# Turned points kept in DRAM for four chunks only; the other chunks split on GpSimd and turned by a transposing transfer during the steady part

**Profiler page.** The page is one execution under the profiler, slowest core; times in us unless marked ns, Lnnn a source line. Parts: engine busy times, 40 slices in busy tenths (PEclk is TensorE's granted clock), DMA queues, the critical chain, the costliest instruction groups (busy, mean ns, idle before and its releaser), DMA issues.

```text
span 1025.2 us, 27211 instructions
## 1 busy us (share of the span) xinstructions
PE 962.1 (94%) x6388; PEld 498.0 (49%) x6388; DVE 749.2 (73%) x2205; ACT 659.0 (64%) x1606; POOL 203.7 (20%) x437
## 2 busy tenths in 40 slices
PE   7676777999999999999999999999999999999796
PEld 5553333555555555555555555555555555555343
DVE  5676856688787787887877878878778788787563
ACT  5555544667666766676666666766666667666553
POOL 6770011111111211111112111111121111111100
PEclk9789989999999999999999999999999999999999
DMA  9999930111101101111011011110110111101000
GB/s 344 385 403 305 261 75 19 48 28 29 47 25 41 35 25 47 28 28 48 25 41 35 25 47 29 27 48 25 41 35 25 47 29 27 49 25 31 22 15 22
DMA packets 67272, 74.13 MB, mean 72 GB/s; under 512 B 33470, under 2 KB 55782, under 8 KB 65881
## 3 DMA queue, kind: packets, MB, share of 16 engines
q1 hardware_dynamic: 67225, 73.55, 23.9%
HBM read 40.81 MB, written 23.55 MB: 63 GB/s over the span
## 4 chain that ended last, share of the span: by engine, by line
PE 87%; DMA 5%; DVE 3%; issue 2%; ACT 2%; SPq 0%; ACTq 0%; DVEq 0%
PE y L1414 46%; PE up L1440 24%; PE up L1427 7%; DMA GW<-in_x 4%; PE y L1494 2%; PE TB L1456 1%; PE TB L1480 1%; PE SM L1468 1%; DMA E4T<-E 1%; PE up L1269 1%; DVE hlo L969 1%; DVE GW L944 1%; PE y L1302 1%; PE TB L1252 0%; PE SM L1488 0%
## 5 line engine op out<-in xcount | busy, mean ns | idle before, releaser
L969 DVE SCALAR_TENSOR_TENSOR hlo<-up,hhi 128x500 f16<-128x500 f32 x736 | 493.9, 671 | 180.6 <-ACT hhi L678 174.6
L678 ACT ACTIVATE hhi<-up 128x500 f16<-128x500 f32 x736 | 430.3, 586 | 212.3 <-PE up L1440 130.2
L1440 PE MATMUL up<-ytb,W1B 128*128 (+1 forms) x1104 | 274.9, 379 | 11.4 <-issue 11.1
L1414 PE MATMUL y<-hhi,W2A 128*128 128x500 f16 x736 | 216.1, 375 | 3.3 <-DVE hlo L969 3.1
L1414 PE MATMUL y<-hhi,GW 128*128 128x500 f16 x736 | 215.8, 375 | 0.4 <-DVE hlo L969 0.4
L1440 PEld LDWEIGHTS up<-ytb,W1B 128*128 x1104 | 108.3, 98 | 146.8 <-issue 37.2
L1427 PE MATMUL up<-E4T,GW 128*128 (+1 forms) x368 | 138.5, 379 | 0.0
L1414 PE MATMUL y<-hlo,W2A 128*128 128x500 f16 x368 | 138.0, 375 | 0.0
L1414 PE MATMUL y<-hlo,GW 128*128 128x500 f16 x368 | 137.6, 374 | 0.0
L1414 PEld LDWEIGHTS y<-hhi,W2A 128*128 x736 | 68.5, 97 | 71.9 <-issue 18.8
L1414 PEld LDWEIGHTS y<-hhi,GW 128*128 x736 | 66.4, 97 | 59.8 <-issue 9.3
(11 more groups left out here) (176 smaller groups left out, 996.9 us busy)
## 6 DMA issues: line engine op xcount, KB each, us to landing
xth<-x_turned SPq DMA_DIRECT2D x46, 250.0 KB, 2.8
out<-yout SPq DMA_DIRECT2D x46, 250.0 KB
GW<-in_x SPq DMA_DIRECT2D x10, 1024.0 KB, 10.2
x_turned<-GW SPq DMA_DIRECT2D x10, 1000.0 KB, 9.5
wraw<-in_moe_w SPq DMA_DIRECT2D x16, 512.0 KB, 10.7
W1B<-in_moe_w SPq DMA_DIRECT2D x8, 512.0 KB, 11.3
spare<-in_moe_w SPq DMA_DIRECT2D x4, 512.0 KB, 7.4
GW<-GW SPq DMA_DIRECT2D x8, 256.0 KB, 8.8
```

What stands on the lines that cost most here:

```text
L678: nc.scalar.activation(hhi[:, (u % UP) * CT:(u % UP + 1) * CT], ups[u % UP][:, 0:CT], ACT.Relu).then_inc(s["hi_done"], 1)
L969: nc.vector.scalar_tensor_tensor(hlo[:, o:o + CT], ups[u % UP][:, 0:CT], 0.0, hhi[:, o:o + CT], ALU.max, ALU.subtract).then_inc(s["lo_done ...
L1414: ins = mm(y[:, 0:CT], W[:, bass.ds(woff + (fb * 2 * C + o), C)], h[:, k * CT:(k + 1) * CT], start=opens and fb == 0 and n == 0, stop=fb = ...
L1440: ins = mm(ups[k][:, 0:CT], W1B[:, bass.ds(woff + (wl * F + fb * P), P)], ytb[:, bass.ds(yoff + yl * CW, CT)], start=n == 0, stop=n == 2)
```

**Old kernel.**

| quantity | value |
|---|---|
| median time | 1032.28 us |
| profiled execution, its own time | 1027.04 us |
| its span in the trace | 1025.2 us |
| PE / DVE / ACT / POOL busy | 94% / 73% / 64% / 20% |
| HBM read / written | 40.81 MB / 23.55 MB |
| step of the steady part, PE busy | 179.94 of 180.00 us from 220 to 400 us |
| last mixing of points (setup) begins | 89.79 us |
| chain: share of PE / DMA / DVE | 87% / 5% / 3% |

**Computes.**

```python
def mab(q, kv):                       # scale = 1/sqrt(128)
    s = scale * (q @ kv.transpose(0, 2, 1)); s = s - s.max(-1, keepdims=True)
    a = np.exp(s); a /= a.sum(-1, keepdims=True) + 1e-09
    return a @ kv
h = mab(I, x)                         # x (2, 11456, 128), I (2, 32, 128): needs all points
x = mab(x, h).reshape(22912, 128)
# layer one: argmax over 8 experts of cosine(x, emb) / tau, gate = softmax there
out[mask] = gate_w[mask, None] * (np.maximum(x[mask] @ w1[e], 0.0) @ w2[e])   # w1 (8,128,1024), w2 (8,1024,128)
# layer two: the same on layer one's result, logits x @ w_gate + modality_bias[modality_id], its own w1, w2
```

**Patch.**

`x_turned` holds the first quad alone (four chunks); the eleven other stores are gone, and with them ScalarE's waits for them (it waits for the scores of the quad that held the slot instead). Chunks 4 to 45 are read again from `x` in the steady part, scaled and split by three GpSimd operations on 125x512 elements, and turned by a transposing transfer of 1024 columns. Layer one's raw first weights get six places instead of four (two of them the buffers of the attention weights), and the order of the late setup transfers is changed.

```diff
-        xth = sb("xth", [P, 2 * CT + 4], f16)
-        pex = sb("pex", [P, 2, CT])
-        pexT = sb("pexT", [TQ, 2, TJ * P])
+        xth = sb("xth", [P, 2 * TJ * P], f16)
+        xraw = sb("xraw", [P, TJ, C])
+        xs = sb("xs", [P, 2, TJ, C], f16)
+        weights = [sb(n, [P, F]) for n in ("pex", "pexT")]
...
+            return (*(a[:, :].bitcast(f32) for a in halves), stage[:, 0, :], stage[:, 1, :],
+                    weights[0][:, :], weights[1][:, :])[e % 6]
...
             for q in range(NQ):
-                gs = CHUNKS[q]
-                sp.wait_ge(s["lo_ready"], gs[-1] + 1)
-                sp.dma_start(XTD[q, :, 0:len(gs) * 2 * CT],
-                             xT[:, q % XT_N * STREAMS:q % XT_N * STREAMS + len(gs), :].rearrange("p g n -> p (g n)")
-                             ).then_inc(s[f"x_stored{q % XT_N}"], 16)
+                if q == 1:
+                    sp.wait_ge(s["lo_ready"], STREAMS)
+                    sp.dma_start(XTD, xT[:, 0:STREAMS, :].rearrange("p g n -> p (g n)")).then_inc(s["x_stored"], 16)
...
+            def load_raw(g):
+                if g > STREAMS:
+                    sp.wait_ge(s["x_split"], 3 * (g - STREAMS))
+                sp.dma_start(xraw[0:TQ, :, :].rearrange("p j c -> p (j c)"), points_of(xf, g, 0, TQ)).then_inc(
+                    s["x_raw_loaded"], 16)
+
+            def turn_points(g):
+                sp.wait_ge(s["x_split"], 3 * (g - STREAMS) + 3)
+                sp.wait_ge(s["chunk_scores"], g)
+                sp.dma_start_transpose(xth[:, :].rearrange("c (n q) -> c n q", q=P),
+                                       xs[:, :, :, :].rearrange("q h j c -> q (h j c)")).then_inc(s["x_turned"], 16)
...
             def sp_step(c):
                 l2, l1, ry, rx, xq = parts(c)
+                if xq and c >= 0:
+                    turn_points(c + 4)
+                    if c + 5 < NCH:
+                        load_raw(c + 5)
                 if rx:
                     turn(c + 3)
-                if xq:
-                    if c > -4:
-                        sp.wait_ge(s["chunk_scores"], c + 4)
+                if xq and c < 0:
                     load(c + 4)
...
+                if e == 4:
+                    sp.wait_ge(s["p_transposed"], NQ)
+                if e == 5:
+                    sp.wait_ge(s["mixed_in"], NQ)
+                if e >= 6:
+                    sp.wait_ge(s["g_product"], 2 * (e - 5))
...
             load_w2b(2)
             load_w2b(3)
+            load_w1a(4)
+            load_w1a(5)
             turn(0)
-            sp.wait_ge(s["chunk_scores"], 1)
             load(1)
-            load_w1a(4)
+            load_w1a(6)
             load_w2b(4)
-            load_w1a(5)
-            load_w1a(6)
+            load_w1a(7)
             load_w2b(5)
             copy_group(0)
-            load_w1a(7)
             load_w2b(6)
             copy_group(1)
+            load(2)
             load_w2b(7)
-            sp.wait_ge(s["chunk_scores"], 2)
-            load(2)
+            turn(1)
             copy_group(2)
-            turn(1)
             copy_group(3)
...
             def gp_step(c):
                 l2, l1, ry, rx, xq = parts(c)
                 p, t = c + 3, c + 1
+                if xq and not (isinstance(c, int) and c < 0):
+                    hi, lo = xs[0:TQ, 0, :, :], xs[0:TQ, 1, :, :]
+                    hold(gp, "x_raw_loaded", 16 * c + 16)
+                    nc.gpsimd.tensor_scalar(xraw[0:TQ, :, :], xraw[0:TQ, :, :], S_X, None, ALU.mult).then_inc(
+                        s["x_split"], 1)
+                    gp.wait_ge(s["x_split"], 3 * c + 1)
+                    hold(gp, "x_turned", 16 * c + 16)
+                    nc.gpsimd.tensor_copy(hi, xraw[0:TQ, :, :]).then_inc(s["x_split"], 1)
+                    gp.wait_ge(s["x_split"], 3 * c + 2)
+                    nc.gpsimd.tensor_tensor(lo, xraw[0:TQ, :, :], hi, ALU.subtract).then_inc(s["x_split"], 1)
...
                 if q >= XT_N:
-                    act.wait_ge(s[f"x_stored{q % XT_N}"], 16 * (q // XT_N))
+                    act.wait_ge(s["scores_done"], q - XT_N + 1)
...
-                            o = xl * CT + j * TQ
+                            o = xl * CT + j * TQ if early else (xl * TJ + j) * P
```

More of the change, by code:

```diff
@@ L109, in attention_two_moe_kernel @@
         stage, w2s = wraw[:, 0:2, :], wraw[:, 2:4, :]
-        xth = sb("xth", [P, 2 * CT + 4], f16)
-        pex = sb("pex", [P, 2, CT])
-        pexT = sb("pexT", [TQ, 2, TJ * P])
+        xth = sb("xth", [P, 2 * TJ * P], f16)
+        xraw = sb("xraw", [P, TJ, C])
+        xs = sb("xs", [P, 2, TJ, C], f16)
+        weights = [sb(n, [P, F]) for n in ("pex", "pexT")]
+        pex = weights[0][:, :].rearrange("p (k n) -> p k n", k=2)[:, :, 0:CT]
+        pexT = weights[1][0:TQ, :].rearrange("p (k n) -> p k n", k=2)
         hacc = sb("hacc", [P, NB, C + 1])
@@ L127, in attention_two_moe_kernel @@
         HT16 = sb("HT16", [P, 2, NB * M], f16)
-        XTD = nc.dram_tensor("x_turned", (NQ, P, STREAMS * 2 * CT), f16, kind="Internal").ap()
+        XTD = nc.dram_tensor("x_turned", (P, STREAMS * 2 * CT), f16, kind="Internal").ap()
         ident = sb("ident", [P, P])
@@ L202, in attention_two_moe_kernel @@
             "up_done hi_done lo_done pass_done ranks_spread input_kept masked "
-            "chunk_loaded chunk_scores chunk_max chunk_dif chunk_exp "
+            "chunk_loaded x_raw_loaded x_split x_turned chunk_scores chunk_max chunk_dif chunk_exp "
             "e4_hi_ready e4_ready e4t_ready "
@@ L213, in attention_two_moe_kernel @@
         names += [f"{w}_loaded{e}" for w in ("w1a", "w2b") for e in range(NE)]
-        names += [f"x_loaded{k}" for k in range(XR_N)] + [f"x_stored{k}" for k in range(XT_N)]
+        names += [f"x_loaded{k}" for k in range(XR_N)] + ["x_stored"]
         s = {n: sem(n) for n in names}
@@ L244, in w1a_raw @@
         def w1a_raw(e):
-            return (*(a[:, :].bitcast(f32) for a in halves), stage[:, 0, :], stage[:, 1, :])[e % 4]
+            return (*(a[:, :].bitcast(f32) for a in halves), stage[:, 0, :], stage[:, 1, :],
+                    weights[0][:, :], weights[1][:, :])[e % 6]
         def w2b_raw(e):
@@ L256, in attention_two_moe_kernel @@
         PE_EARLY = {7: (0,), 9: (5,), 12: (8,)}
-        ACT_FILL = {-2: {0: (4,), NF + 4: (8,), NF + 5: (11,)}, -1: {NF + 1: (4,), NF + 4: (8,), NF + 5: (11,)}}
+        ACT_FILL = {-2: {NF + 1: (4,), NF + 4: (8,), NF + 5: (11,)}, -1: {NF + 1: (4,), NF + 4: (8,), NF + 5: (11,)}}
         DVE_FILL = {NF: (1,), NF + 1: (2, 3), NF + 2: (4, 5, 6), NF + 3: (7,), NF + 4: (8, 9), NF + 5: (10,),
@@ L386, in load @@
             def load(g):
-                q, k = quad_of(g)
-                sp.dma_start(xth[:, 0:2 * CT], XTD[q, :, k * 2 * CT:(k + 1) * 2 * CT]).then_inc(s["chunk_loaded"], 16)
+                if g >= 1:
+                    sp.wait_ge(s["chunk_scores"], g)
+                sp.dma_start(xth[:, 0:2 * CT], XTD[:, g * 2 * CT:(g + 1) * 2 * CT]).then_inc(s["chunk_loaded"], 16)
+            def load_raw(g):
[5 more added lines that the diff above has]
+                sp.wait_ge(s["x_split"], 3 * (g - STREAMS) + 3)
+                sp.wait_ge(s["chunk_scores"], g)
+                sp.dma_start_transpose(xth[:, :].rearrange("c (n q) -> c n q", q=P),
+                                       xs[:, :, :, :].rearrange("q h j c -> q (h j c)")).then_inc(s["x_turned"], 16)
             def loadm(g):
@@ L424, in load_w1a @@
                     sp.wait_ge(s["w_lo_ready"], e + 3)
-                if e >= 4:
-                    sp.wait_ge(s["g_product"], 2 * (e - 3))
+                if e == 4:
[4 more added lines that the diff above has]
+                    sp.wait_ge(s["g_product"], 2 * (e - 5))
                 sp.dma_start(w1a_raw(e), w1a[e, :, :]).then_inc(s[f"w1a_loaded{e}"], 16)
@@ L449, in repeat_second @@
                 sp.dma_start(G[0:P // 2, NE * F:GSZ], G[P // 2:P, NE * F:GSZ]).then_inc(s["g_repeated"], 16)
-            sp.wait_ge(s["x_stored0"], 16)
+            sp.sem_inc(s["x_turned"], 16)
+            sp.wait_ge(s["x_stored"], 16)
             load(0)
+            load_raw(STREAMS)
             load_w1a(0)
@@ L458, in _ @@
             load_w1a(3)
-            for slot in range(XT_N):
-                sp.wait_ge(s[f"x_stored{slot}"], 16 * len(range(slot, NQ, XT_N)))
             load_w2b(2)
             load_w2b(3)
+            load_w1a(4)
+            load_w1a(5)
             turn(0)
-            sp.wait_ge(s["chunk_scores"], 1)
             load(1)
-            load_w1a(4)
+            load_w1a(6)
             load_w2b(4)
-            load_w1a(5)
-            load_w1a(6)
+            load_w1a(7)
             load_w2b(5)
             copy_group(0)
-            load_w1a(7)
             load_w2b(6)
             copy_group(1)
+            load(2)
             load_w2b(7)
-            sp.wait_ge(s["chunk_scores"], 2)
-            load(2)
+            turn(1)
             copy_group(2)
-            turn(1)
```

(20 more changed lines are left out.)

**Estimate beforehand.** The prediction took transfers to bound the setup's pass over the points and TensorE to fill the steady part. From 1032.3 us it took 17 for the pass and 4 for the transposing transfer, giving 1011 us, range 1002 to 1022.

**Effect.** The kernel now needs 0.57% less time.

| kernel | median | lowest to highest | ratio to before, 95% interval |
|---|---|---|---|
| before | 1032.55 us | 1028.43 to 1035.91 | |
| after | 1026.32 us | 1021.69 to 1031.09 | 0.9943 [0.9921, 0.9965] |

The change saves 6.2 us (1032.55 - 1026.32); 21 us were forecast. The profiled executions are closer together than the medians (spans 1025.2 and 1023.8 us): the profiled execution of before, 1027.04 us, happened to be quicker than every one of its twelve timed runs.

The account below looks back on a forecast made before the run.

Parts of the forecast that it names:

- The transfers did bound the pass before: Setup pass over the points, 0 to 80 us: DMA share 0.98 to 1.03, TensorE busy only 28 of each 40 us.
- The pass would then end near 73 us: Setup pass over the points: with the stores gone it should end near 73 us rather than 90, 17 us gained.
- 28 us of transfer less: Setup stores: about 10.8 MB removed, at some 375 GB/s about 28 us of transfer, not all of it won.
- 4 us from sending the second transposing transfer of E4 ahead of two copy groups: End of the setup: the chain waits 9.26 us for this transfer; moving it ahead takes 4 us back.
- 0 us for the steady part: 42 steady steps: GpSimd has room, the larger transposing transfer has over 4 us of slack, so 0 us added.
- 3 us of new GpSimd work into a step: Each of 42 steady steps: GpSimd gets perhaps 3 us more work, an estimate, which it has room for.
- 2.4 us of issue: Each steady step: SyncE issues a transposing transfer of twice the size, about 2.4 us against 1.20 us.

**Why the forecast was right in direction and three times too large.**

**The cause.** The change removes eleven stores, 10.8 MB, from a setup pass over the points that waited for its transfers. With the stores alone dropped from the kernel before, the time fell to 0.9951 of it [0.9929, 0.9973], about as much as with the whole change (0.9943 [0.9921, 0.9965]); with the stores put back into the changed kernel it was 1.001. The gain is 6 us and not the 21 forecast because the pass at once met its next limit: its last matmul (the "last mixing") starts at 90.6 us before, and at 90.6, 90.0, 89.2 and 89.1 us in four traces with the changed pass.

**The transfers did bound the pass before: right.** Letting VectorE do its weight split one quad later changed nothing in the kernel before (1.0 [0.998, 1.0021]); in the changed kernel it gave 0.9905 in place of 0.9943, about 4 us, with intervals that just overlap. Clear of noise is the larger pair: with that edit, GpSimd's weight scaling dropped and the one store that stayed sent a turn earlier, the changed kernel took 1019.09 us (0.9875 [0.9854, 0.9896]) against 1025.99 beside it; the same kernel with the eleven stores put back took 1032.66 us (1.0013).

**The pass would then end near 73 us: wrong, and the failed step.** The forecast took a floor from busy time (TensorE 64 us, GpSimd 57 us) and a few us for dependencies. It passed over that a quad goes through TensorE, ScalarE and VectorE in turn, with few buffers between, and that VectorE and GpSimd hold each other up on the way. What holds the pass after is seen in the timeline of the changed kernel:

```profile
48.37 1.04 POOL L563 CAST W2A<-W1B 128x1024 f16<-128x1024 f32 x1
49.42 1.08 ACT L657 ACTIVATE W1B<-wraw 128x1024 f16<-128x1024 f32 x1
49.49 2.14 POOL L565 TENSOR_TENSOR W2A<-W1B,W2A 128x1024 f16<-128x1024 f32 x1
50.53 2.19 DVE L855 SCALAR_TENSOR_TENSOR W1B<-wraw,W1B 128x1024 f16<-128x1024 f32 x1 [0.16 <-ACT W1B L657]
51.60 3.74 POOL L561 TENSOR_SCALAR W1B<-W1B 128x1024 f32<-128x1024 f32 x1
55.41 1.04 POOL L563 CAST W2A<-W1B 128x1024 f16<-128x1024 f32 x1
56.45 1.07 ACT L657 ACTIVATE W1B<-wraw 128x1024 f16<-128x1024 f32 x1
```

A quad takes 7.03 us here (49.42 to 56.45), and one matrix on GpSimd takes 55.41 - 48.37 = 7.04 us: the two run in step, and they hold each other up. VectorE's low half starts at 50.53 while GpSimd's subtraction runs until 51.63, and ends 1.09 us after that, though such an instruction takes 1.20 us where nothing disturbs it; the GpSimd scaling that starts at 51.60 takes 3.74 us where others take 2.77. Without the GpSimd scaling the low halves' median fell from 1740 to 1226 ns. With 32 of 1024 columns of VectorE's split computed, the last mixing still came only at 85.2 us: a split that takes 0.17 us by itself took 1.04 to 1.70 us as long as GpSimd was at work.

This hold-up is the smaller part: a matrix on GpSimd takes 6.07 us in the run with 32 columns, and 7.04 here. GpSimd's weight splits are over at 71.7 us, and the last three rounds still take 6.7, 6.1 and 4.4 us (the transfers are full again there, DMA share 1.05 from 72 to 90 us, but no engine waits for a load of points). Over the whole pass there are eleven rounds from the first quad's maximum at 13.1 us to the last one's at 86.8, 6.7 us each on average (4.4 to 9.3); 3.8 us later comes the last mixing, at 90.6 and not 73. Before the change the same eleven rounds took 6.8 us each: the limit by transfers and the limit by rounds lay close together.

The Trainium skill, page "SBUF — State Buffer", section "Who interferes with whom", states that VectorE with two SBUF inputs contends with a GpSimd instruction that reads SBUF, and that the shared pair is an exclusive lock in which the later one blocks. The trace agrees: the low half has two SBUF inputs, started second, and ran as if it had waited until 51.63 us. Beside GpSimd's scaling the lock does not last for the whole instruction: with 32 columns a low half that started at 62.15 us ended at 63.21, while a scaling begun at 62.12 ran until 64.91. The split of the points, which reads PSUM and one SBUF input, kept its length (672 ns on average in after, 673 before).

**28 us of transfer less: right in amount, not won.** HBM writes fell by 10.75 MB. No run shows how early the transfers alone would let the pass end: the earliest last mixing measured is 83.0 us, with the three edits together. The shorter the pass's own chain, the more the stores cost: two pairs of kernels that differ by the eleven stores and their waits alone are about 9 us apart (1.001 and 0.9921, the first quad's store sent early in both) and, with the chain shortened, 13.6 us (1032.66 and 1019.09).

**4 us from sending the second transposing transfer of E4 ahead of two copy groups: wrong.** With that one transfer put back behind the copies the kernel took 1025.04 us (0.9934), no slower. Before, the chain of waits named that transfer (9.26 us), but the products' copies landed no earlier (SyncE's queue waited 8.4 us for them, until 131.88 us); in the changed kernel the chain has `DMA GW<-GW` for 7.59 us in its place.

**0 us for the steady part: right.** GpSimd's busy time from 220 to 400 us rose from 30.50 to 63.20 us and TensorE's stayed at 179.9 of 180. With the stores put back and the steady change kept, the kernel took 1.001 of before. The forecast had put 3 us of new GpSimd work into a step; it is 1.50 + 0.61 + 1.16 = 3.3 us. The transfer of twice the size was put at 2.4 us of issue and took 1.23.

**What the forecast did not count.** The change also moved the one store that stayed from the first turn of the transfer loop to the second, and ScalarE waits 4.2 us for it. Sent a turn earlier, it let the last mixing come at 87.5 us, and the kernel took 0.9921 of before in place of 0.9943; the intervals overlap, so the 2 us are likely and not shown.

**Open.** Where the 6 us lie is settled only in part. The first matmul of layer two starts at 164.0 and 165.5 us in two traces of the kernel before (one of them with VectorE's split a quad later), and at 164.2, 162.2, 160.5 and 162.6 us in four with the setup of the changed kernel (one of them with the transfer of E4 put back), so 2 to 3 us lie in the setup on average. With the stores put back into the changed kernel it starts at 169.0 us, 6.6 us after the mean of those four, which fits the 7 us between their times (1.001 and 0.9943). From that matmul to the last of its line two executions of the same changed kernel took 849.3 and 853.4 us, so the rest can't be placed by these traces.

**What to carry to other kernels.**

The busy time of each engine is a floor, not a forecast: when the limit of a stage is to be taken away, follow one round of the stage through all its engines (here 6.7 us per quad) and multiply it, and look for instructions of a side engine that slow it. Before taking away a large cost, try a small edit to the next limit in both kernels: edits worth nothing while the cost is there and about 5 us once it is gone say where the rest of the gain is stuck. Put helper work on GpSimd beside VectorE instructions whose inputs are not both in SBUF.

**What the runs showed of the hardware that was not expected.**

- GpSimd and VectorE slowed each other in the steady part too, where TensorE stayed at 179.9 of 180 us: `lw<-ld,idx`, 64 elements per row with both inputs in SBUF, went from 215 ns at the median to 635 ns (at most 217 and 699), with GpSimd's new split running beside it (in the step shown above it takes 0.64 us from 306.16, and GpSimd's subtraction ends at 306.72). The split of the hidden units, from PSUM, took 671 ns on average before and 672 after.

```profile
L1119 DVE SCALAR_TENSOR_TENSOR lw<-ld,idx x48: 215/635/699, 116.0 to 1002.3; 125x64 f32<-125x64 f32 x48
```

- A transposing transfer of 1024 columns took far less than twice as long as one of 512: issue 1.23 us against 1.19, landing 3.1 us against 2.5 (medians of after).

```profile
E4T<-E SPq DMA_TRANSPOSE x46, 2.5
xth<-xs SPq DMA_TRANSPOSE x42, 3.1
```

- Reading the high halves twice in layer two, with as many matmuls, gave 5.3 us (1025.99 to 1020.7). In the traces TensorE's queue does about half of the register operations at that line (387 against 731 between 170 and 990 us), so the computed weight addresses are a likely cause; no run took them away by themselves.
